# Smaller pieces at two places: the weight split of layer 2 and the last two steps of a fused attention and two-layer kernel

### What is the reference?

```python
def _attn_ref(q, k, v, beta):                 # B=4, H=8, S=768, D=48
    k_n = k / (np.linalg.norm(k, axis=-1, keepdims=True) + 1e-06)
    state = np.zeros((B, H, D, D), dtype=np.float32)
    for t in range(S):
        y[:, :, t] = np.einsum('bhd,bhde->bhe', q[:, :, t], state)
        v_old = np.einsum('bhde,bhd->bhe', state, kt)
        state = state + bt[:, :, :, None] * np.einsum('bhd,bhe->bhde', kt, vt - v_old)
    return y

def _moe_ref(x, w_in, w_out):                 # x (3072, 384), w_in (384, 2048), w_out (2048, 384)
    h = x @ w_in
    g = np.maximum(h, 0.0) + np.log1p(np.exp(-np.abs(h)))
    return (g @ w_out).astype(np.float32)

def _moe2_ref(x, w_in, w_out):
    h = x @ w_in
    g = h * np.cos(h)
    return (g @ w_out).astype(np.float32)
```

### What does the change do?

The subtraction by which POOL makes the low half of a weight piece of layer 2, 128x1536 in one instruction, becomes four instructions of 128x384. (`low_quarters` did that for some pieces of layer 1 already.) The products of the last two steps are no longer made step by step over all four blocks of tokens, but block by block: six matmuls for block 0, six for block 1, and so on, and each block has a semaphore count of its own. Each block is copied when it is complete, by DVE (0 and 2) or ACT (1 and 3), and stored as two transfers of 96 KB, one issued by SP and one by ACT. Before, the store of the last tile was four transfers of 192 KB, all issued by SP.

```diff
--- before.py
+++ after.py
@@ -199,7 +199,7 @@
     log_ready, rounded, turn_ready = sem("log_ready"), sem("rounded"), sem("turn_ready")
     g_hi_set, g_ready, g_used = sem("g_hi_set"), sem("g_ready"), sem("g_used")
     acc_taken = [sem(f"acc_taken{m}") for m in range(MT)]
-    x_hi_set, x_lo_set = sem("x_hi_set"), sem("x_lo_set")
+    x_hi_set, x_lo_set, last_sum = sem("x_hi_set"), sem("x_lo_set"), sem("last_sum")
 
 
     def cid(c, job, i=0):
@@ -274,6 +274,13 @@
 
     def piece_of(is_in, ft):
         return next((n for n in range(NP) if pieces1[n][1] == is_in and pieces1[n][2] == ft), None)
+
+    def store_last(eng, m, h):
+
+        eng.wait_ge(acc_taken[m], 2 * TILES if m < KT else TILES)
+        dst = out.rearrange("(hh bb c s i) f -> hh c i s bb f", hh=2, bb=2, c=NCH, s=2)
+        eng.dma_start(dst[h, TILES - 1, :, m // 2, m % 2, :],
+                      res[1][C * h:C * h + C, m * DM:(m + 1) * DM]).then_inc(stored[1], 16)
 
     block = ctx.enter_context(nc.Block())
 
@@ -389,9 +396,12 @@
                 sp.wait_ge(x_hi_set, t - TILES + 1)
                 sp.wait_ge(x_lo_set, t - TILES + 1)
                 load_x(t + 2)
-            store_out(t)
+            if t + 1 < 2 * TILES:
+                store_out(t)
+        for m in range(MT):
+            store_last(sp, m, 0)
         for s in range(2):
-            sp.wait_ge(stored[s], 64 * TILES // 2)
+            sp.wait_ge(stored[s], 64 * TILES // 2 + 64 * s)
 
 
     @block.gpsimd
@@ -449,13 +459,11 @@
             pool.wait_ge(w_hi_set, n + 1)
             nc.gpsimd.tensor_tensor(lo, staged(STAGE1, stage1, pieces1, n), hi.bitcast(FP32), ALU.subtract).then_inc(w_split, 1)
 
-        def low_quarters(n):
-
-            hi, lo = halves(pieces1, n)
+        def low_quarters(hi, lo, whole):
+
             for i in range(WCH):
                 part = slice(i * DM, i * DM + DM)
-                last = nc.gpsimd.tensor_tensor(lo[:, part], staged(STAGE1, stage1, pieces1, n)[:, part], hi[:, part].bitcast(FP32),
-                                               ALU.subtract)
+                last = nc.gpsimd.tensor_tensor(lo[:, part], whole[:, part], hi[:, part].bitcast(FP32), ALU.subtract)
             last.then_inc(w_split, 1)
 
         def split(stages, stage, loaded, pieces, n, done):
@@ -463,7 +471,7 @@
             pool.wait_ge(loaded[stages[n]], loads_until(stages, pieces, n))
             nc.gpsimd.tensor_copy(hi, staged(stages, stage, pieces, n)).then_inc(wp_hi_set, 1)
             pool.wait_ge(wp_hi_set, done + 1)
-            nc.gpsimd.tensor_tensor(lo, staged(stages, stage, pieces, n), hi.bitcast(FP32), ALU.subtract).then_inc(w_split, 1)
+            low_quarters(hi, lo, staged(stages, stage, pieces, n))
 
         def low_x(t):
             pool.wait_ge(x_hi_set, t - TILES + 1)
@@ -480,7 +488,7 @@
         pool.wait_ge(w_split, EARLY)
         for n in range(EARLY, NP):
             pool.wait_ge(w_hi_set, n + 1)
-            low_quarters(n)
+            low_quarters(*halves(pieces1, n), staged(STAGE1, stage1, pieces1, n))
         for c in range(2, NCH):
             clean(c)
             scale_blocks(c)
@@ -733,6 +741,14 @@
                 act.wait_ge(act_step, n * 2 + 1)
                 nc.scalar.activation(t, t, ACT.Sin, bias=consts[:, 1:2], scale=-2 * math.pi).then_inc(act_step, 1)
 
+        def take_last():
+            act.wait_ge(stored[1], stores_before(2 * TILES - 1))
+            for m in range(1, MT, 2):
+                act.wait_ge(last_sum, m + 1)
+                copy(res[1][:, m * DM:(m + 1) * DM], acc[m][:, 0:DM]).then_inc(acc_taken[m], 1)
+                for n in range(m - 1, m + 1):
+                    store_last(act, n, 1)
+
         def take_acc(t):
             act.wait_ge(g_used, (t + 1) * FT)
             if t < TILES:
@@ -770,7 +786,9 @@
                     main(n)
                 if ft == 6 and t + 1 < 2 * TILES:
                     x_next(t + 1)
-            take_acc(t)
+            if t + 1 < 2 * TILES:
+                take_acc(t)
+        take_last()
 
 
     @block.vector
@@ -1068,8 +1086,12 @@
                     lead(n + 1)
                 if n < LAST:
                     main(n)
-            if t >= TILES:
+            if TILES <= t < 2 * TILES - 1:
                 take_acc(t)
+        dve.wait_ge(stored[1], stores_before(2 * TILES - 1))
+        for m in range(0, MT, 2):
+            dve.wait_ge(last_sum, m + 1)
+            nc.vector.tensor_copy(res[1][:, m * DM:(m + 1) * DM], acc[m][:, 0:DM]).then_inc(acc_taken[m], 1)
 
 
     @block.tensor
@@ -1414,6 +1436,20 @@
                     last = mm(dst, wo_lo[:, ft, cols], hi[:, :], start=False, stop=final)
             last.then_inc(g_used, 1)
 
+        def last_products():
+
+            for m in range(MT):
+                cols = slice(m * P, (m + 1) * P)
+                dst = acc[m][:, 0:DM]
+                for n in (LAST - 2, LAST - 1):
+                    pe.wait_ge(g_ready, n + 1)
+                    ft = n % FT
+                    hi, lo = g_hi[gring(n)], g_lo[gring(n)]
+                    mm(dst, hi[:, cols], wo_hi[:, ft, :], start=False, stop=False)
+                    mm(dst, hi[:, cols], wo_lo[:, ft, :], start=False, stop=False)
+                    last = mm(dst, lo[:, cols], wo_hi[:, ft, :], start=False, stop=n == LAST - 1)
+                last.then_inc(last_sum, 1)
+
         begin()
         first()
         product1(0)
@@ -1427,10 +1463,11 @@
                 next(jobs)
         for n in range(FUSED + 1, FUSED + 3):
             product1(n)
-        for n in range(FUSED, LAST):
+        for n in range(FUSED, LAST - 2):
             if n + 3 < LAST:
                 product1(n + 3)
             product2(n)
+        last_products()
 
 
 # ---- launch: one core; inputs and output as the reference has them ----
```

### What does the profiler show before the change?

The page is one execution under the profiler, slowest core; times in us unless marked ns, Lnnn a source line. Parts: engine busy times, 40 slices in busy tenths (PEclk is TensorE's granted clock), DMA queues, the critical chain, the costliest instruction groups (busy, mean ns, idle before and its releaser), DMA issues.

```text
span 1041.0 us, 26077 instructions
## 1 busy us (share of the span) xinstructions
PE 989.5 (95%) x11416; PEld 847.6 (81%) x11416; DVE 729.8 (70%) x1094; ACT 505.5 (49%) x813; POOL 324.7 (31%) x383
## 2 busy tenths in 40 slices
PE   4587999999999999999999999999999999999997
PEld 3476878788878888887788887999999999999996
DVE  5945875768586768755654897777777777687775
ACT  3534653563455355344535535545455445454443
POOL 2099358802950691186000673100101001010000
PEclk8659999999999999999999999999999999999999
DMA  8033213102110310011004411002020020000101
GB/s 186 18 71 71 78 48 63 47 2 48 32 47 19 62 46 3 18 33 47 18 2 140 140 55 61 1 1 61 1 58 4 1 61 1 15 16 1 31 1 31
DMA packets 100704, 42.66 MB, mean 41 GB/s; under 512 B 76496, under 2 KB 95952, under 8 KB 100592
## 3 DMA queue, kind: packets, MB, share of 16 engines
q1 hardware_dynamic: 96320, 40.12, 15.3%
q10 hardware_dynamic: 4272, 0.89, 0.5%
HBM read 31.56 MB, written 9.44 MB: 39 GB/s over the span
## 4 chain that ended last, share of the span: by engine, by line
PE 88%; DVE 7%; ACT 2%; issue 1%; DMA 0%; SPq 0%; DVEq 0%; ACTq 0%
PE wide L1388 9%; PE wide L1390 8%; PE wide L1389 8%; PE wide L1413 4%; PE wide L1414 4%; PE wide L1412 4%; PE bank L1389 4%; PE bank L1390 4%; PE bank L1388 4%; PE wide L1408 3%; PE wide L1410 3%; PE wide L1409 3%; PE bank L1410 3%; PE bank L1409 3%; PE bank L1408 3%; PE bank L1412 3%
## 5 line engine op out<-in xcount | busy, mean ns | idle before, releaser
L1388 PE MATMUL wide<-x_hi,wi_hi 128*128 128x512 f32 x408 | 167.2, 410 | 1.5 <-DVE x_lo L845 1.5
L1045 DVE TENSOR_TENSOR g_lo<-tmp,g_hi 128x512 fp32r<-128x512 f32 x192 | 160.0, 833 | 6.6
L1390 PE MATMUL wide<-x_hi,wi_lo 128*128 128x512 f32 x408 | 161.0, 395 | 0.0
L1389 PE MATMUL wide<-x_lo,wi_hi 128*128 128x512 f32 x408 | 160.8, 394 | 0.0
L725 ACT ACTIVATE tmp<-wide 128x512 f32<-128x512 f32 x88 | 52.6, 598 | 205.8 <-PE wide L1390 205.7
L1036 DVE SCALAR_TENSOR_TENSOR tmp<-wide,tmp 128x512 f32<-128x512 f32 x88 | 60.6, 688 | 123.2 <-ACT tmp L729 122.9
L443 POOL TENSOR_TENSOR inv<-inv,blk 128x31 f32<-128x31 f32 (+15 forms) x155 | 116.5, 752 | 12.2
L1043 DVE CAST g_hi<-tmp 128x512 fp32r<-128x512 f32 x192 | 103.4, 539 | 20.1 <-DVE tmp L1036 0.9
L470 POOL TENSOR_TENSOR x_lo<-x_raw,x_hi 128x1536 fp32r<-128x1536 f32 x6 | 23.5, 3910 | 273.1 <-ACT x_hi L504 273.1
L1026 DVE TENSOR_SCALAR tmp<-tmp 128x512 f32<-128x512 f32 x96 | 55.1, 574 | 69.2 <-ACT tmp L716 69.2
L440 POOL TENSOR_TENSOR blk<-blk,inv 128x31 f32<-128x31 f32 (+15 forms) x155 | 93.0, 600 | 12.4
(11 more groups left out here) (139 smaller groups left out, 2187.0 us busy)
## 6 DMA issues: line engine op xcount, KB each, us to landing
stage<-in_moe_w_in SPq DMA_DIRECT2D x32, 192.0 KB, 3.4
stage<-in_moe_w_out SPq DMA_DIRECT2D x8, 768.0 KB, 5.2
qn<-in_q SPq DMA_DIRECT2D x24, 192.0 KB, 3.7
res_v<-in_v SPq DMA_DIRECT2D x24, 192.0 KB, 3.6
x_t<-x_res SPq DMA_DIRECT2D x6, 768.0 KB, 3.6
x_raw<-x_t SPq DMA_DIRECT2D x6, 768.0 KB, 6.3
out_x<-res SPq DMA_DIRECT2D x24, 192.0 KB, 3.0
kn<-in_k SPq DMA_DIRECT2D x40, 96.0 KB, 3.0
```

The source lines that it names most:

```text
L1045: nc.vector.tensor_tensor(lo, g, hi.bitcast(FP32), ALU.subtract).then_inc(g_ready, 1)
L1388: mm(dst, wi_hi[:, ft, kt, :], hi[:, kt, :], start=(kt == 0), stop=False)
L1389: mm(dst, wi_hi[:, ft, kt, :], lo[:, kt, :], start=False, stop=False)
L1390: last = mm(dst, wi_lo[:, ft, kt, :], hi[:, kt, :], start=False, stop=(kt == KT - 1))
```

### What were the times without the change?

| | |
|---|---|
| time, median of 3 executions | 1044.28 us (1043.46 to 1045.52) |
| time of the profiled execution | 1042.99 us |
| its span in the trace | 1041.0 us |
| PE busy | 989.5 us (95%) |
| DVE, ACT, POOL busy | 729.8, 505.5, 324.7 us |
| share of PE in the chain that ended last | 88% |
| from one matmul of 384 columns to the next, in the chain of the last 15 us | 0.17 us |
| step from one DMA issue to the next of one store, and issue to landing (median) | 0.6 us, 3.0 us |

### Faster or slower?

The edit hardly moved the run time (-0.45%).

| | before | after |
|---|---|---|
| median time | 1044.28 us | 1038.44 us (1037.76 to 1042.23) |
| profiled execution, span | 1042.99, 1041.0 us | 1037.76, 1035.8 us |
| PE busy | 989.5 us | 986.7 us |
| DVE busy | 729.8 us | 719.9 us |

The ratio of the times is 0.9955, with a 95% interval of 0.9944 to 0.9967, that is 4.7 us less (3.4 to 5.8). The forecast was 2.4 us less, 1041.9 us, with a range down to 1040.7.

What follows compares the result with a forecast made beforehand. PE was taken to bound both changed places, with a tail of copies and stores after it at the end. Gains of 1.4 + 1.0 = 2.4 us gave 1044.3 - 2.4 = 1041.9 us, range 1040.7 to 1043.3.

Steps and rivals of the forecast that it cites:

- Where the split acts: POOL's low-half subtraction in four parts: the g_lo PE waits for comes 1.2 to 1.8 us earlier, 1.4 us gained.
- 1.8 us is the most it can be: PE's only wait between 560 and 680 us, for g_lo, caps the gain from the four-part subtraction at 1.8 us.
- The end: Last two steps and stores: PE loses 1.1 us, two ACT issues follow the last copy; 1.0 us gained.

### Why the forecast fell short

**Where the split acts, the wait was sized right.** The forecast said that a DVE operation which ends only with POOL's 3.52 us instruction holds back the g_lo that PE waits for, and that four parts make it come 1.2 to 1.8 us earlier, 1.4 us gained. The wait became 0.3 us: 1.5 us saved, in each of six traces with the four parts where nothing else delayed g_lo (455.0 us from POOL's first weight piece to step 190, against 456.5 with the wait and full clock). The Trainium skill, SBUF — State Buffer, section "Who interferes with whom", says that VectorE and GpSimd share one pair of ports, and of a VectorE instruction in a two-port mode that whoever issues first "gets the shared pair for the whole instruction". The trace agrees: DVE's 3.19 us operation ended at 640.43, just after POOL's at 640.15, and with parts of 1.1 us the same operation took 0.70.

**"1.8 us is the most it can be" did not hold in the traces.** The step took PE's wait as the whole cost. In the kernel before, PE came out of that wait at 643.06 and worked at half clock from about 644.1 to 647.5 us, in both traces of that kernel; it lost 1.6 us more there (458.1 and 458.0 us from POOL's first weight piece to step 190, against 456.5 in a kernel with the same wait but no half clock behind it). The chain of waits of the kernel before had it plainly: steps from one matmul to the next of 0.32 us instead of 0.17. The forecast counted waits and not the pace behind them, and so it has no term for this. The Trainium skill, TensorE: Matmul & The Clock Gate, section "What's actually happening", gives the engine two levels, 1.2 and 2.4 GHz; the windows agree, 0.50 and 1.00, with values between only where a window holds both.

**The end was right in its mechanism, but its term was half as large as the measured one.** Forecast: PE loses 1.1 us to the new wait for the last g_lo, the stores give back 2.1, sum 1.0 us. Measured: PE loses 1.3 us (4.46 to 5.77 us from step 190 to its last matmul's end), the tail behind PE shrinks from 6.6 to 3.4 us, sum 1.95 us. Two terms were too long. The forecast put both of ACT's last issues behind the last copy; the first began with it, at 1032.48 both, as it stores half of the block before, so that the last began near 1033.0, 0.6 us behind PE's end and not 1.3. And the forecast gave the last store 3.0 to 3.5 us to the end of the kernel, from 192 KB transfers that land in 3.0 us; the 96 KB ones landed in 2.1 to 2.2 us, and the end came 2.8 us after the last issue began (1035.8 less 1033.0).

**The block order was not the source of that gain.** With the matmuls of the last two steps in their old order, but each block copied when complete and stored in halves on two queues, the end took 8.5 us from step 190, against 9.1 in the change and 11.1 before: by the traces the order costs 0.6 us net, since PE waits 1.06 us for the last g_lo (the times, 1038.87 and 1038.83 us, do not separate the two). With the block order kept and the eight stores on one queue it took 10.4 us. How the gain divides between early copies, smaller stores and the second queue was not run piece by piece.

**The main cause of the outcome.** The change made the kernel 4.7 us faster in one timing (3.4 to 5.8) and 5.0 in another (3.8 to 6.3), where 2.4 was forecast. The main cause is the sum of the two places that were changed: the matrix engine waits 0.3 us instead of 1.8 for the g_lo that POOL's long subtraction had held back (1.5 us), and the kernel ends 9.1 us after step 190 begins instead of 11.1 (1.95 us, twice the term of the forecast). These 3.5 us came back in every trace of a kernel that had the part in question and nothing to undo it. The traces hold 1.6 us of avoided half clock besides, 5.0 us in sum. So the term of the forecast that was certainly wrong is that of the end, 1.0 us where the traces have 1.95; the limit of 1.8 us for the split failed in the traces, by 1.6 us of clock for which it had no term. By 3.5 us alone the time would have been 1040.8, just within the forecast's range; by the traces it is the clock that carries it beyond, but the first timing's interval still holds 3.5, so the timings do not prove that part.

**What stays open.** Whether each execution of the kernel before has the half clock. It was in both its traces, but not with the same 1.8 us wait in the kernel that had only the new end, nor in the changed kernel where four extra DVE operations had put a wait of 1.7 us back; what else decides it wasn't found. The subtraction alone, which should have gained 3.1 us if the half clock were always avoided, was timed at 0.9 us (-0.2 to 2.1, which excludes 3.1) and 1.9 us (0.4 to 3.4), and filling the wait with matmuls at 0.2 (-1.3 to 1.7) instead of 1.6. The unchanged part ahead of POOL's first weight piece took between 571.7 and 576.6 us in the eleven traces, 571.7 and 573.6 in the change's two; it scatters by more than what is disputed, and that its length differs from kernel to kernel was not ruled out. In the second pair of traces, for one, the spans differ by 3.1 us only (1040.9 and 1037.8), as that part was 1.9 us longer in the changed kernel; and twelve executions of the subtraction alone fell into six of 1040.4 to 1041.1 us and six of 1043.6 to 1045.4. So that the half clock carries the last 1.6 us of the timed gain is what the traces suggest, not what the timings prove.

### What carries over to other kernels?

Behind a wait of the matrix engine look at the pace of the matmuls that follow, too: in two of four traces here a wait of 1.8 us stood before 3.4 us at half clock. Where DVE and POOL work on the same critical chain, cut POOL's long instructions: four parts cost POOL 0.8 us (3.52 to 4.32) and gave PE 1.5. At the end of a kernel many small stores on two queues, issued as blocks are copied, beat few large ones on one issued behind all copies (8.5 against 11.1 us from step 190 in the traces); keep the engine that feeds them in the order that leaves it no wait.

### What did the runs show of the hardware?

- The half clock set in about 1 us after PE had resumed work, not in the wait (1.00 from 641 to 643 us, 0.77 then 0.50 behind it), and of four waits of 1.7 to 1.8 us in the same place only two were followed by it.
- A transfer issued by ACT does not wait for ACT's own copy ahead of it in the program when that copy isn't what it depends on: both began at 1032.48. The other way round ACT's copy did wait: with the matmuls in their old order it began 0.6 us after PE's last matmul, right behind ACT's two issues (1032.18 plus 1.42 us; the copy at 1033.65).
- One issue took 0.48 us on SP where it had pauses, and 0.60 us (0.62 from one to the next) back to back with one queue (stores of 96 KB both).
- Parts help one operation and hold back others: POOL's four parts of 1.1 us made DVE's later g_lo take 1.39 us instead of 0.69, and still that g_lo came 1.5 us earlier against PE's work.
